# Attention and a gated perceptron on one core: the last 64 queries of both heads of a pair in one score unit

### What does this kernel compute?

```python
# attention: q, k, v are [4 batches, 8 heads, 576, 64]; scale = 1/8, tau = 0.02
scores = scale * q @ k.T
thresh = max(scores, axis=-1) - tau
scores = where(scores >= thresh, scores, -1e9) - max
attn = exp(scores); attn /= sum(attn) + 1e-9
x = (attn @ v) laid out as [4, 576, 512]
# token mixing of rank 32, then a perceptron 512 -> 2048 -> 512
u = x + (x.T @ U @ V).T
x = u + relu(u @ w_ch1) @ w_ch2
# causal convolution over 5 tokens as a gate
out = (sigmoid(conv5(x)) * (x @ w_val)) @ w_out
```

### What does the change do?

The steps of a pair take 128, 128, 128 and 128 rows, and a fifth, joint step takes the last 64 queries of both heads together as one unit of 128 rows. The queries of the two heads are stored with 64 columns of zeros beside the last 64, so that a 128-column block of weights has the queries of one head and zeros for the other; the scores of both heads are accumulated in the same bank, the keys of the second head rotated by slicing them. A pair thus has nine units in place of ten. The transposed weights of the joint step are written to the two sides of those of the fourth step (64 + 128 + 64 columns), and its values are taken with the fourth step's, in ten matmuls of 192 columns. Normalising that step takes three operations in place of one. The first queries are prepared in four pieces in place of three, and a memset writes the zeros once. In the diff, empty lines are left out.

```diff
-Q_START = [0, 128, 256, 384, 480]
-Q_ROWS = [128, 128, 128, 96, 96]
-QB = len(Q_ROWS)
-STEPS = PAIRS * QB
-UNITS = 2 * QB
+BLOCKS_A_PAIR = 5
+JOINT = BLOCKS_A_PAIR - 1
+STEPS = PAIRS * BLOCKS_A_PAIR
+UNITS = 2 * KM + 1
+SCORE_UNITS = PAIRS * UNITS
+OUTPUTS = PAIRS * KM
+PAIR_COLS = 4 * S + TAIL
...
+def step_of(n):
+    return n // UNITS * BLOCKS_A_PAIR + n % UNITS // 2
+def last_unit(m):
+    return m // BLOCKS_A_PAIR * UNITS + min(m % BLOCKS_A_PAIR * 2 + 1, UNITS - 1)
+def output_of(m):
+    return m // BLOCKS_A_PAIR * KM + min(m % BLOCKS_A_PAIR, KM - 1)
+def is_joint(m):
+    return m % BLOCKS_A_PAIR == JOINT
...
-    pt = sb("probs_t", [P, 3, 2 * KM + 2, P])
+    pt = sb("probs_t", [P, (2 * KM + 2) * 3 * P])
+    pt_odd = pt[:, 0:(2 * KM + 2) * 2 * P].rearrange("p (k c) -> p k c", k=2 * KM + 2)
+    pt_even = pt[:, (2 * KM + 2) * 2 * P:(2 * KM + 2) * 3 * P].rearrange("p (k c) -> p k c", k=2 * KM + 2)
+    ODD = slice(TAIL, TAIL + P)
...
+    def head_parts(hd):
+        start = hd % 6 // 2 * PAIR_COLS + hd % 2 * (2 * S + TAIL)
+        return split[:, start:start + 2 * S]
+    def keys_high(hd):
+        return head_parts(hd)[:, (0, S)[hd % 2]:][:, 0:S]
+    def queries_of(hd):
+        return head_parts(hd)[:, (S, 0)[hd % 2]:][:, 0:S]
+    def stored_rows(hd, block):
+        start = block * P + (TAIL if hd % 2 else 0)
+        return queries_of(hd)[:, start:start + P]
+    def last_rows_apart(pair, a):
+        start = pair % 3 * PAIR_COLS + 2 * S - TAIL + a * TAIL
+        return split[:, start:start + P]
+    def first_queries(piece):
+        if piece == 3:
+            return split[:, 2 * S - TAIL:2 * S - TAIL + 2 * P].rearrange("p (a s) -> p a s", a=2)[:, :, 0:TAIL]
+        both = split[:, S:S + 2 * (S + P)].rearrange("p (a s) -> p a s", a=2)
+        return both[:, :, QUERIES[piece]]
...
+    def main_keys(n, kb):
+        start = n % UNITS % 2 * (S + TAIL) + kb * P
+        return probs[:, (step_of(n) + 1) % 3, start:start + P]
+    def turned(m):
+        return pt_odd[:, :, ODD] if m % BLOCKS_A_PAIR % 2 else pt_even
...
     def transpose_tails(pe, m):
-        rows = Q_ROWS[m % QB]
-
-        until(pe, o_evac, m)
+        place = (m + 1) % 3
+        until(pe, o_evac, output_of(m))
+        if is_joint(m):
+            pe.wait_ge(tail_evac, m)
         pe.wait_ge(inv_spread, m + 1)
-        nc.tensor.transpose(psum[:, O_BANK, P:P + rows], probs[0:rows, (m + 1) % 3, 2 * S - P:2 * S],
-                            ident[0:rows, 0:rows])
-        nc.tensor.transpose(psum[:, O_BANK, 2 * P:2 * P + rows], probs[0:rows, (m + 1) % 3, KM * P:KM * P + P],
-                            ident[0:rows, 0:rows])
-        mm = nc.tensor.transpose(psum[:, O_BANK, 3 * P:3 * P + rows], inv_cols[0:rows, m % 3],
-                                 ident[0:rows, 0:rows])
+        if is_joint(m):
+            nc.tensor.transpose(psum[:, O_BANK, P:2 * P], probs[:, place, S - TAIL:S + TAIL], ident[:])
+            nc.tensor.transpose(psum[:, O_BANK, 2 * P:3 * P], probs[:, place, S - P:S], ident[:])
+        else:
+            nc.tensor.transpose(psum[:, O_BANK, P:2 * P], main_keys(last_unit(m), KM - 1), ident[:])
+            nc.tensor.transpose(psum[:, O_BANK, 2 * P:3 * P], probs[:, place, KM * P:KM * P + P], ident[:])
+        mm = nc.tensor.transpose(psum[:, O_BANK, 3 * P:4 * P], inv_cols[:, m % 3], ident[:])
         mm.then_inc(tail_ready, 1)
     def weigh_values(pe, m):
-        rows, pair = Q_ROWS[m % QB], m // QB
-        if m % QB == 0:
+        pair = m // BLOCKS_A_PAIR
+        if m % BLOCKS_A_PAIR == 0:
             pe.wait_ge(v_in[pair % 3], 48 * (pair // 3 + 1))
-        pe.wait_ge(t_evac, 2 * m + 2)
+        pe.wait_ge(t_evac, last_unit(m) + 1)
         pe.wait_ge(tail_evac, m + 1)
         for kb in range(KM + 1):
             v_block = v_main[:, pair % 3, kb] if kb < KM else v_tail[:, pair % 3]
             for a in range(2):
-                moving = pt[:, m % 3, a * KM + kb, 0:rows] if kb < KM else pt[:, m % 3, 2 * KM, 0:rows]
-                mm = nc.tensor.matmul(psum[D * a:D * a + D, O_BANK, 0:rows],
-                                      v_block[:, D * a:D * a + D], moving,
-                                      start=(kb == 0), stop=(kb == KM))
+                block = a * KM + kb if kb < KM else 2 * KM
+                if is_joint(m):
+                    cols = slice(a * TAIL, a * TAIL + TAIL + P)
+                    out, moving = psum[D * a:D * a + D, O_BANK, cols], pt_odd[:, block, cols]
+                else:
+                    out, moving = psum[D * a:D * a + D, O_BANK, 0:P], turned(m)[:, block]
+                mm = nc.tensor.matmul(out, v_block[:, D * a:D * a + D], moving, start=(kb == 0), stop=(kb == KM))
         mm.then_inc(o_ready, 1)
     def evac_tails(act, m):
-        rows = Q_ROWS[m % QB]
         act.wait_ge(tail_ready, m + 1)
-        nc.scalar.copy(pt[:, m % 3, 2 * KM - 1:2 * KM + 2, 0:rows],
-                       psum[:, O_BANK].rearrange("p (a b) -> p a b", a=4)[:, 1:4, 0:rows]).then_inc(tail_evac, 1)
+        if is_joint(m):
+            blocks = pt_odd.rearrange("p i (u c) -> p i u c", c=TAIL)
+            turned_tails = psum[:, O_BANK, P:3 * P].rearrange("p (u c) -> p u c", c=TAIL)
+            nc.scalar.copy(blocks[:, 2 * KM, 0:4:3], turned_tails[:, 0:4:3])
+            inverses = psum[:, O_BANK, 3 * P:4 * P].rearrange("p (u c) -> p u c", c=TAIL)
+            nc.scalar.copy(blocks[:, 2 * KM + 1, 0:4:3], inverses).then_inc(tail_evac, 1)
+        else:
+            nc.scalar.copy(turned(m)[:, 2 * KM - 1:2 * KM + 2],
+                           psum[:, O_BANK, P:4 * P].rearrange("p (a b) -> p a b", a=3)).then_inc(tail_evac, 1)
     def normalise(dve, m):
-        rows, q0 = Q_ROWS[m % QB], PAD + Q_START[m % QB]
-        dve.wait_ge(o_ready, m + 1)
-        nc.vector.tensor_tensor(x_t[:, m // QB, q0:q0 + rows], psum[:, O_BANK, 0:rows],
-                                pt[:, m % 3, 2 * KM + 1, 0:rows], ALU.mult).then_inc(o_evac, 1)
+        x_pair, inverses = x_t[:, m // BLOCKS_A_PAIR], 2 * KM + 1
+        dve.wait_ge(o_ready, output_of(m) + 1)
+        if is_joint(m):
+            q0 = PAD + (KM - 1) * P
+            nc.vector.tensor_tensor(x_pair[:, q0:q0 + P], psum[:, O_BANK, ODD], pt_odd[:, inverses, ODD], ALU.mult)
+            for a in range(2):
+                head, cols = slice(D * a, D * a + D), slice(a * (TAIL + P), a * (TAIL + P) + TAIL)
+                done = nc.vector.tensor_tensor(x_pair[head, PAD + KM * P:PAD + S], psum[head, O_BANK, cols],
+                                               pt_odd[head, inverses, cols], ALU.mult)
+            done.then_inc(o_evac, 1)
+        else:
+            q0 = PAD + m % BLOCKS_A_PAIR * P
+            nc.vector.tensor_tensor(x_pair[:, q0:q0 + P], psum[:, O_BANK, 0:P], turned(m)[:, inverses], ALU.mult
+                                    ).then_inc(o_evac, 1)
...
-        low = split[D:P, 0:2, 0, QUERIES[2]]
-        nc.gpsimd.tensor_tensor(low, scaled[D:P], low.bitcast(F32), ALU.subtract).then_inc(first_q_split[2], 1)
+        low = first_queries(2)[D:P]
+        nc.gpsimd.tensor_tensor(low, scaled[D:P, :, 0:2 * P], low.bitcast(F32), ALU.subtract
+                                ).then_inc(first_q_split[2], 1)
+        pool.wait_ge(first_q_hi, 4)
+        low = first_queries(3)[D:P]
+        nc.gpsimd.tensor_tensor(low, scaled[D:P, :, 2 * P:], low.bitcast(F32), ALU.subtract
...
+            hd = 2 * pair + a
+            queries = stored_rows(hd, block)
             for h in range(2):
-                out = psum[0:Q_ROWS[b], 2 * (n % 3) + h, 0:HALF]
+                out = psum[:, 2 * (n % 3) + h, 0:HALF]
                 cols = slice(h * HALF, (h + 1) * HALF)
-                nc.tensor.matmul(out, split[:, hd, 0, rows], split[:, hd, 1, cols], start=True, stop=False)
-                mm = nc.tensor.matmul(out, split[:, hd, 0, rows], k_lo[:, hd, cols], start=False, stop=True)
+                nc.tensor.matmul(out, queries, keys_high(hd)[:, cols], start=True, stop=False)
+                mm = nc.tensor.matmul(out, queries, k_lo[:, hd % 6, cols], start=False, stop=True)
             mm.then_inc(s_ready, 1)
-        def transpose_main(m, a):
-            n, rows = 2 * m + a, Q_ROWS[m % QB]
+        def score_last_rows(n):
+            until(pe, probs_done, n - 2)
+            pair = n // UNITS
+            if pair == 0:
+                pe.wait_ge(apart_ready, 1)
+            pieces = [[(0, 0, 0, HALF), (1, 0, TAIL, TAIL + HALF)],
+                      [(0, 0, HALF, S), (1, 0, TAIL + HALF, S), (1, S - TAIL - HALF, 0, TAIL)]]
+            for h in range(2):
+                products = [(a, start, keys[:, k0:k1]) for a, start, k0, k1 in pieces[h]
+                            for keys in (keys_high(2 * pair + a), k_lo[:, (2 * pair + a) % 6])]
+                for i, (a, start, keys) in enumerate(products):
+                    out = psum[:, 2 * (n % 3) + h, start:start + keys.shape[1]]
```

(176 more changed lines are left out.)

137 lines of the change are left out of this document (71 added, 66 removed).

### What does the profiler show before the change?

One profiled execution on the slowest core, in us unless ns is written; L12 is line 12 of the kernel. 1 busy time (PEld: TensorE's weight loads), 2 busy tenths in 40 slices (PEclk: granted clock), 3 DMA queues, 4 the chain that ended last, 5 costly groups with the idle time before them and its releaser, 6 DMA issues.

```text
span 820.7 us, 17555 instructions
## 1 busy us (share of the span) xinstructions
PE 814.5 (99%) x6922; PEld 773.2 (94%) x6922; DVE 438.5 (53%) x994; ACT 396.2 (48%) x1020; POOL 401.7 (49%) x294
## 2 busy tenths in 40 slices
PE   8999999999999999999999999999999999999998
PEld 7899888989889899999999999999999999998987
DVE  7999999999999864423232322413224123366231
ACT  7999999999999843212111211212212112334232
POOL 5999877888775100190470831905509248057000
PEclk9999999999999999999999999999999999999999
DMA  6454444334432022000000000000000103122221
GB/s 168 114 131 117 116 100 116 99 87 110 105 87 69 15 74 82 26 1 31 1 30 1 1 30 1 1 30 2 30 1 1 56 14 94 59 84 96 82 81 65
DMA packets 28768, 49.37 MB, mean 60 GB/s; under 512 B 5456, under 2 KB 15248, under 8 KB 28688
## 3 DMA queue, kind: packets, MB, share of 16 engines
q1 hardware_dynamic: 25648, 43.18, 19.8%
q10 hardware_dynamic: 3040, 5.08, 1.7%
HBM read 38.81 MB, written 8.85 MB: 58 GB/s over the span
## 4 chain that ended last, share of the span: by engine, by line
PE 96%; POOL 2%; DVE 1%; DMA 0%; issue 0%; SPq 0%; ACT 0%; POOLq 0%; ACTq 0%
PE psum L181 11%; PE psum L833 8%; PE psum L832 8%; PE psum L834 8%; PE psum L819 8%; PE psum L817 8%; PE psum L818 8%; PE psum L338 7%; PE psum L349 7%; PE psum L339 5%; PE psum L1121 2%; PE psum L1122 2%; PE psum L1123 2%; PE psum L1138 2%; PE psum L1139 2%; PE psum L1140 2%
## 5 line engine op out<-in xcount | busy, mean ns | idle before, releaser
L965 DVE SCALAR_TENSOR_TENSOR h_lo<-psum,h_hi 128x288 fp32r<-128x288 f32 x128 | 58.6, 458 | 243.0 <-ACT h_hi L886 243.0
L886 ACT ACTIVATE h_hi<-psum 128x288 fp32r<-128x288 f32 x128 | 52.7, 412 | 254.5 <-PE psum L819 253.8
L819 PE MATMUL psum<-u_split,w_lo 128*128 128x288 f32 x508 | 150.4, 296 | 0.0
L817 PE MATMUL psum<-u_split,w_hi 128*128 128x288 f32 x508 | 150.2, 296 | 0.0
L818 PE MATMUL psum<-u_split,w_hi 128*128 128x288 f32 x508 | 150.0, 295 | 0.0
L1039 POOL TENSOR_TENSOR conv<-x_t,cw 128x576 f32<-128x576 f32 x14 | 16.1, 1153 | 241.0 <-DVE x_t L973 240.4
L584 DVE TENSOR_REDUCE neg_max<-psum 128x1 f32<-128x576 f32 (+1 forms) x160 | 119.2, 745 | 20.2 <-PE psum L339 20.2
L593 DVE SCALAR_TENSOR_TENSOR probs<-psum,thresh,exp_scores 128x576 f32<-128x576 f32 (+1 forms) x160 | 129.3, 808 | 0.0
L435 ACT ACTIVATE exp_scores<-psum,neg_max 128x576 f32<-128x576 f32 (+1 forms) x160 | 118.3, 739 | 0.0
L338 PE MATMUL psum<-qk_split 128*128 128x288 f32 (+1 forms) x320 | 103.7, 339 | 1.2 <-DVE probs L593 0.4
L817 PEld LDWEIGHTS psum<-u_split,w_hi 128*128 128x128 f32 x508 | 95.6, 188 | 0.7
(11 more groups left out here) (135 smaller groups left out, 1917.7 us busy)
## 6 DMA issues: line engine op xcount, KB each, us to landing
qk_raw<-in_qk SPq DMA_DIRECT2D x60, 288.0 KB, 4.3
out<-o_sb ACTq DMA_DIRECT2D x17, 256.0 KB, 2.0
v_main<-in_v SPq DMA_DIRECT2D x16, 256.0 KB, 4.5
w_stage<-in_w SPq DMA_DIRECT2D x16, 256.0 KB, 2.8
conv<-in_w SPq DMA_DIRECT2D x16, 256.0 KB, 2.6
conv_dram<-conv SPq DMA_DIRECT2D x7, 576.0 KB, 2.8
gates<-conv_dram SPq DMA_DIRECT2D x7, 576.0 KB, 3.7
w_val_stage<-in_w_val SPq DMA_DIRECT2D x4, 256.0 KB, 3.1
```

The source lines that it names most:

```text
L817: nc.tensor.matmul(out, w1_hi[:, cols], u_hi[:, half, d], start=(d == 0), stop=False)
L819: mm = nc.tensor.matmul(out, w1_lo[:, cols], u_hi[:, half, d], start=False, stop=(d == DB - 1))
```

### What were the times without the change?

| | us |
|---|---|
| measured, three runs (median) | 822.61, 823.09, 823.88 (823.09) |
| span of the profiled execution | 820.7 |
| share of that span in which PE, DVE, ACT, POOL are busy | 99%, 53%, 48%, 49% |
| share of PE in the chain that ended last | 96% |
| of the 40 us from 80 to 120: PE, DVE, ACT, POOL busy | 40.0, 37.3, 38.0, 32.5 |
| maximum of a unit (DVE), mean of one | 0.745 |
| exponent of a unit (ACT), mean of one | 0.739 |
| threshold of a unit (ACT), mean of one | 0.300 |

### Faster or slower?

Run time went up by 1.3%.

The changed kernel takes 833.92 us (median of 4 runs, 833.76 to 834.23) against 823.11 us before. The ratio is 1.0131, with a 95% interval of 1.0116 to 1.0145: 10.8 us slower.

The account below looks back on a forecast made before the run. TensorE was taken to bound the attention stage. A pair's terms summed to 16.63 us, 0.46 us less, over 16 pairs 7.3 us less; the set-up gave back about 0.5 us: 816.3 us, range 810.5 to 823.0.

Parts of the forecast that it names:

- the forecast 0.46: Attention stage, each pair: the terms sum to 16.63 us, 0.46 us less than the old pair's 17.09.
- Four full steps at 3.56 us, 14.24 us: Attention pair on TensorE: four steps of 128 rows at 3.56 us each make 14.24 us.
- Ten score matmuls of the joint unit, 1.05 us: Joint half step on TensorE: ten score matmuls add 1.05 us a pair, estimated from four taking about 0.5 us.
- Seven transposes 0.77 us, wider values 0.57 us: Joint half step on TensorE: seven more transposes add 0.77 us, ten value matmuls of 192 columns 0.57 us a pair.
- No wait in the sum: Joint step: the 16.63 us a pair holds only TensorE's steps, matmuls and transposes, with no term for waits.
- a serialised joint step: Joint step's tails, copies and three normalising operations run serially: stall of 0.8 us a pair, 829 us; slower had chance 0.14.
- About 0.5 us lost at the start, for the set-up: Kernel start: a memset and one more piece of the first queries give back about 0.5 us.
- The later stages keep their work: Mixing and perceptron stages, after attention: their work stays the same, with no time added or saved.
- VectorE holds the 96-row steps back: Old attention steps: VectorE and ScalarE, busy 37.3 and 38.0 of 40 us, keep 96-row steps from their shorter matmuls' full gain.

### Why was the prediction wrong?

The prediction said 816.3 us and faster; it measured 833.9 us and slower. It read the bound rightly: TensorE sets the attention stage, so a score unit less on VectorE and ScalarE gives nothing by itself. Cutting six of the joint unit's ten score matmuls took 0.60 us off a pair, cutting a third of the columns of its values 0.53 us, and one multiplication on VectorE in place of three nothing.

The main cause is that TensorE waits for ScalarE twice around the joint step, 0.51 and 0.15 us, 0.66 us a pair, which the prediction's sum put at nothing. A pair takes 17.53 us against 17.09, 5.7 us over 13 pairs. Less its waits it would take about 16.87 us, an estimate from the same trace, and the old pair less its one wait of 0.10 us about 16.99. So the joint step does save TensorE work, but 0.12 us and not the forecast 0.46, and the waits turn the small gain into a loss. With the joint unit's main copies on VectorE a pair takes 17.27 us and has 0.40 us of waits: again 16.87 without them. No run removed all the waits, so that a pair would then beat the old one is not shown.

The saving is small because the old kernel's narrow steps were worth much. With every step at 128 rows it takes 18.05 us a pair; its two 96-row steps take 0.96 us off that, since transposes and values get 64 rows narrower in all. The new kernel gives them up for a unit less. The other half of the time lost lies at the start and at the handover, the fifth and sixth points below.

- *Four full steps at 3.56 us, 14.24 us.* The new kernel's measure 3.59 and 3.60 us: 0.16 us too little a pair. The 3.56 us were read from a step of the old kernel whose scores are those of 96-row units, 0.48 us where the first unit of 128 rows takes 0.51; its step that begins with a 128-row unit took 3.60 us.
- *Ten score matmuls of the joint unit, 1.05 us.* They take 1.26 us, where two ordinary units take 1.09 (0.51 and 0.58). The prediction let the short ones cost less. Their weight loads are 0.10 to 0.14 us apart whether they have 288, 224 or 64 columns; by the old kernel's rows 128 columns of weights take 0.11 us to load, and each of the ten loads 128, half of them zeros. Sharing the unit thus saves VectorE and ScalarE work and costs TensorE more scores than two units.
- *Seven transposes 0.77 us, wider values 0.57 us.* Measured 0.70 and 0.53: right.
- *No wait in the sum.* This is the step that failed, and the largest miss: two gaps of 0.51 and 0.15 us, 0.66 of the 0.90 us a pair. The prediction named a serialised joint step as the way to end slower, with 0.8 us a pair and 829 us, but gave slower a chance of 0.14 and put nothing of it into the sum. It looked for the wait at the output bank, behind three multiplications; one in their place gained nothing (834.1 us). The longer gap is at the transpose bank. The unpaired unit puts two sets of transposes into it with a single unit's scores (0.58 us) between them and no values; before the bank is free, ScalarE has an exponent and the two main copies to do. With half of the joint unit's copies left out the kernel took 828.7 us, with the main ones on VectorE 828.4. Copying before the exponent took the gap away, but made the kernel slower, 836.8 us: VectorE got its exponent late, and the wait came back at the output bank.
- *About 0.5 us lost at the start, for the set-up.* The set-up cost nothing that shows (the first exponent starts at 8.43 us, before at 8.56), but the first two pairs took 3.1 us more. The nine units bring TensorE to the second pair earlier, but GpSimd finishes that pair's second head at 24.7 us in both kernels. The gain became a wait of 2.09 us, and soon after it the granted clock was at 1.2 GHz for 3.4 us. Filling the wait with 20 transposes kept 2.4 GHz and gave back 1.4 us. Shortening GpSimd's work by giving some to VectorE moved the wait into the first pair.
- *The later stages keep their work.* They do, but the last pair and the handover lost 1.7 us and the rest 0.8. The last values now have 192 columns and come later. Before, values of the last but one step stood between the mixing matmuls and the perceptron, and TensorE had work while the mixed tokens were split; after, it waits 0.7 us there. This was read from the trace and not tried.
- *VectorE holds the 96-row steps back.* It hardly does. With steps of 116 and 112 rows, the same sum, the old kernel took 822.7 us, a ratio of 1.0000 (0.9992 to 1.0009). Both have one short wait a pair, for a ScalarE copy: 0.10 us with the narrow steps and 0.20 with the even ones.

Together: 0.16 + 0.21 + 0.66 - 0.07 - 0.04 = 0.92 us a pair, nearly the 0.90 between 16.63 and 17.53. The first two terms are TensorE's own work, the third the waits, the last two where the forecast was a little high. No version that was tried with the whole computation beats the old kernel.

### What carries over to other kernels?

Count a merged unit by the instructions that the bounding engine issues, not by the rows or columns that it covers: zeros beside the data load like data (128 columns in 0.11 us, 96 in 0.08), and a short matmul costs its weight load. When a step is priced from a row of the old kernel, look at the widths of that row. Before an odd unit is put into a software pipeline that runs in pairs, lay out by hand what happens between two uses of each single buffer; and when a kernel's steady state gets shorter, look for the stage at the start that another engine feeds.

### What did the runs show of the hardware?

A wait of 2.09 us on TensorE was followed by 3.4 us at a granted clock of 0.5 (1.2 of 2.4 GHz), from 25.5 us on, about 0.8 us after the wait had ended. This cost 1.4 to 2.0 us (833.9 us against 832.5 with the wait filled; 830.1 and 830.3 against 828.3 and 828.4 in executions of one and the same kernel). Such a wait did not always bring the clock down. Of nine profiled executions with a wait of 2.06 to 2.75 us in the first two pairs, seven had a low stretch; with half of the joint unit's copies left out (2.09 us) and with the joint unit's score matmuls cut to four (2.75 us) the clock stayed at 2.4 GHz, while the same cut with the main copies on VectorE, also after 2.75 us, had 6.8 us of low clock. In the profiled execution of the changed kernel the shorter gaps, 0.51 us in each pair, were not followed by a low clock. So the stretch comes in some executions and not in others, and a difference of 1.8 us between two single executions need not be the change's.

The distance between two weight loads was 0.08 us with 96 columns of weights and 0.11 us with 128.
